# An expert's first weights split in the last four turns of attention instead of the last turn and the routing

### What does this kernel compute?

```python
mask = q_bucket[:, :, :, None] == k_bucket[:, :, None, :]      # 2 x 8 heads, 768 keys, width 64
attn = softmax(where(mask, scale * q @ k.T, -1e9));  x = attn @ v   # x: 1536 x 512
noisy = x @ w_gate + log1p(exp(x @ w_noise)) * noise           # routing: the best 2 of 8 experts
out[tok] += weight * (relu(x[tok] @ w1[e]) @ w2[e])            # w1: 512 x 1024, w2: 1024 x 512
h = out @ w_in;  result = (h - tanh(h)) @ w_out                # 512 x 2048, 2048 x 512
```

### Which lines change?

The first two pieces of expert 0 are loaded at the start of attention. Turns 4 to 7 are written out instead of looped, and each of them splits one piece of expert 0: its first half at tile 5 and its second half at tile 11. The third piece is loaded ahead of the head pair of turn 6 and the fourth ahead of the head pair of turn 7. Before, the last turn split two pieces, a half each at tiles 5, 7, 9 and 11, and the other two were split after the last turn.

```diff
+    SPLIT_FROM = ITERS - 4
...
             body(0, True, False)
-            with eng.Fori(1, ITERS - 1) as it:
+            with eng.Fori(1, SPLIT_FROM) as it:
                 body(it, False, False)
-            body(ITERS - 1, False, True)
+            for it in range(SPLIT_FROM, ITERS):
+                body(it, False, it == ITERS - 1)
...
             load_head(1, 0)
             load_head(1, 1)
-            with sp.Fori(2, ITERS) as it:
+            load_piece(0)
+            load_piece(1)
+
+            def load_pair(it):
                 load_head(it, 0)
                 load_v(it - 1, 0)
                 load_head(it, 1)
                 load_v(it - 1, 1)
-            load_v(ITERS - 1, 0)
-            load_v(ITERS - 1, 1)
...
+            with sp.Fori(2, SPLIT_FROM + 2) as it:
+                load_pair(it)
...
             sp.wait_ge(x_sem, PAIRS // 2)
             store_rows(0, NT)
-            for n in range(4):
-                load_piece(n)
+            load_piece(2)
+            load_pair(SPLIT_FROM + 2)
+            load_piece(3)
+            load_pair(SPLIT_FROM + 3)
+            load_v(ITERS - 1, 0)
+            load_v(ITERS - 1, 1)
...
-                    if last and r % 2 and r >= 5:
-                        split_piece(0, (r - 5) // 4, (r - 5) // 2 % 2)
+                    if isinstance(it, int) and it >= SPLIT_FROM and r % 6 == 5:
+                        split_piece(0, it - SPLIT_FROM, r // 6)
...
-            for c in range(2, 4):
-                for half in range(2):
-                    split_piece(0, c, half)
```

More of the change, by code:

```diff
@@ L373, in _, with load_piece @@
             load_v(0, 1)
+            def load_piece(n):
+                after(sp, w_sem, 2 * n - 2)
+                src = w_source(n // 4, n % 4)
+                sp.dma_start(w_raw[:, n % 2, :].rearrange("p (c f) -> p c f", f=src.shape[2]), src).then_inc(w_in_sem[n % 2], 16)
             with nc.allow_non_contiguous_dma(reason="small gate inputs"):
```

### What does the profiler show before the change?

The page is one execution under the profiler, slowest core; times in us unless marked ns, Lnnn a source line. Parts: engine busy times, 40 slices in busy tenths (PEclk is TensorE's granted clock), DMA queues, the critical chain, the costliest instruction groups (busy, mean ns, idle before and its releaser), DMA issues.

```text
span 1007.8 us, 17376 instructions
## 1 busy us (share of the span) xinstructions
PE 922.8 (92%) x5042; PEld 751.6 (75%) x5043; DVE 427.0 (42%) x814; ACT 363.0 (36%) x788; POOL 504.9 (50%) x626
## 2 busy tenths in 40 slices
PE   4999999999998079999999999999399999999997
PEld 3777777777776068888888888887278878887886
DVE  3677777777777732222222222221253333332222
ACT  2676776776776112222222222221122222222221
POOL 5455555555556586987965554668494100000000
PEclk9999999999999579999999999999699999999999
DMA  8132232232123526876752524244431101001001
GB/s 187 33 70 50 39 71 47 39 70 47 39 74 143 176 69 213 283 269 232 253 184 83 177 84 167 97 153 156 127 126 42 43 14 50 21 1 42 1 1 42
DMA packets 101901, 101.12 MB, mean 100 GB/s; under 512 B 69664, under 2 KB 69664, under 8 KB 101344
## 3 DMA queue, kind: packets, MB, share of 16 engines
q1 hardware_dynamic: 90112, 72.74, 24.1%
q0 software_dynamic: 4400, 14.42, 4.7%
q10 hardware_dynamic: 7344, 13.37, 3.8%
HBM read 78.24 MB, written 22.28 MB: 100 GB/s over the span
## 4 chain that ended last, share of the span: by engine, by line
PE 62%; DVE 5%; issue 2%; ACT 1%; DMA 1%; POOL 1%; DVEq 0%; ACTq 0%; POOLq 0%
PE h_ps L1194 5%; PE h_ps L1196 5%; PE h_ps L1195 5%; PE y_ps L1241 5%; PE y_ps L1242 5%; PE y_ps L1243 5%; PE d_ps L1294 4%; PE d_ps L1296 4%; PE d_ps L1295 4%; PE g_ps L1270 4%; PE g_ps L1272 4%; PE g_ps L1271 4%; PE ht_ps L1226 2%; PE xgt_ps L1184 1%; PE o_ps L1106 1%
## 5 line engine op out<-in xcount | busy, mean ns | idle before, releaser
L538 POOL TENSOR_TENSOR w<-w_raw,w 128x1024 fp32r<-128x1024 f32 x80 | 191.5, 2393 | 6.7
L979 DVE TENSOR_TENSOR ht_lo<-ht_ps,ht_hi 128x512 fp32r<-128x512 f32 x56 | 36.1, 686 | 242.4 <-ACT ht_hi L739 242.4
L445 POOL TENSOR_SCALAR w<-w_raw 128x1024 fp32r<-128x1024 f32 x80 | 85.9, 1074 | 92.2 <-PE y_ps L1243 70.8
L804 DVE TENSOR_REDUCE one_max<-sc_ps 128x1 f32<-128x768 f32 x96 | 91.8, 957 | 21.4 <-PE sc_ps L1085 19.0
L651 ACT ACTIVATE probs<-sc_ps,stats 128x768 f32<-128x768 f32 x96 | 95.3, 992 | 9.4 <-DVE stats L806 7.2
L1085 PE MATMUL sc_ps<-k,q 128*128 128x384 f32 x384 | 86.7, 349 | 10.2 <-POOL k L445 7.7
L1194 PE MATMUL h_ps<-w,xt_hi 128*128 x224 | 91.1, 407 | 0.1
L1241 PE MATMUL y_ps<-w,ht_hi 128*128 x224 | 88.0, 393 | 2.3 <-DVE ht_lo L979 2.3
L1196 PE MATMUL h_ps<-w,xt_lo 128*128 x224 | 88.4, 395 | 0.0
L748 ACT ACTIVATE y_sb<-y_ps 128x512 f32<-128x512 f32 x28 | 16.8, 598 | 198.8 <-PE y_ps L1243 198.8
L1195 PE MATMUL h_ps<-w,xt_hi 128*128 x224 | 88.0, 393 | 0.0
(11 more groups left out here) (164 smaller groups left out, 1776.1 us busy)
## 6 DMA issues: line engine op xcount, KB each, us to landing
w_raw<-in_moe_w SPq DMA_DIRECT2D x32, 1024.0 KB, 5.1
y_slots<-y_sb ACTq DMA_DIRECT2D x28, 256.0 KB, 2.1
x_slots<-x_sb SPq DMA_DIRECT2D x26, 256.0 KB, 3.1
q_in<-in_q SPq DMA_DIRECT2D x32, 192.0 KB, 3.2
k_in<-in_k SPq DMA_DIRECT2D x32, 192.0 KB, 3.9
xg<-x_slots ACTq DMA_DIRECT2D x23, 256.0 KB, 3.3
w_raw<-in_moe_w_in SPq DMA_DIRECT2D x4, 1024.0 KB, 4.8
w_raw<-in_moe_w_out SPq DMA_DIRECT2D x4, 1024.0 KB, 5.1
```

The costliest lines, as they stand in the source:

```text
L538: G.tensor_tensor(lo, src, hi.bitcast(F32), ALU.subtract).then_inc(w_sem, 1)
```

### How long did it take before?

| what | value |
|---|---|
| median of three runs | 1008.92 us (1007.4 to 1010.97) |
| profiled execution, its own time | 1009.51 us |
| its span | 1007.8 us |
| busy: TensorE matmul, VectorE, ScalarE, GpSimd | 92%, 42%, 36%, 50% |
| split of a half piece: copy (L445), subtraction (L538), means | 1.07 us, 2.39 us |
| load of q of one head, half of the columns (192 KB, two per head), to landing | 3.2 us |
| load of k of one head, the same | 3.9 us |

### What was predicted before the run?

The prediction saw TensorE as busiest in the last four turns and a chain of small VectorE operations bounding the routing. 1008.9 - 7.7 - 1.5 + 6 + 8 = 1013.7 us, lowered for overlap to 1012 us, range 1004 to 1018 us.

### What happened to the run time?

Run time went up by 0.67%.

The changed kernel takes 1015.95 us (median of 7 runs, 1013.85 to 1016.73); in the same measurements the kernel before takes 1010.97 us. The ratio is 1.0067, 95% interval 1.0048 to 1.0086: slower. The medians differ by 4.98 us, the ratio stands for 6.8 us, and the profiled spans differ by 1013.6 - 1007.8 = 5.8 us.

What follows compares the result with a forecast made beforehand.

Steps and rivals of the forecast that it cites:

- The gain in the routing: Routing: VectorE's small operations stop stretching beside GpSimd's splits, on the chain that releases the experts; about 7.7 us gained.
- The gain in the last turn: Last turn: two of four splits go, each costing TensorE up to 0.82 us waiting for VectorE's copy; about 1.5 us.
- The six half pieces in the full turns: Turns 4 to 6: each half overruns GpSimd's 1.69 us gap and holds VectorE; about 1 us each, 6 us cost.
- The late heads: Next head pairs' loads, queued behind pieces that wait for splits ending turns 4 and 5, stall TensorE 4 us, twice: 8 us.
- the forecast's 225.7: Time in us when TensorE's first q tile turn of the next pair is due, counting the split's wait; 224.7 without it.
- the last step: Whole kernel: part of the waits will overlap, so the summed 1013.7 us was lowered to a forecast of 1012 us.
- The untrimmed sum: Whole kernel: 1008.9 - 7.7 - 1.5 + 6 + 8 = 1013.7 us, before any allowance for overlapping waits.
- The strongest way to the other side: Turns: loads share DMA engines, VectorE's waits are absorbed; routing's gain remains, near 1003 us. Chance of over 0.3% faster: 0.30.

### Why was the prediction right, and which of its terms were off?

The forecast was 1012 us, slower, in a range of 1004 to 1018 us; measured were 1015.95 us, against 1010.97 us for the kernel before in the same measurements, a ratio of 1.0067. The forecast stood on 1008.92 us for the kernel before, so it said 3.1 us slower; the medians say 5.0 us and the profiled spans 5.8 us.

The main cause of the slowdown: the loads of the next heads were put behind a 1 MB load of weights that may only start when a split at the end of the turn is done. They came late in turns 5 and 6, and TensorE stood. With the heads' loads put in front of the weights and all else kept, the kernel took 1005.62 us (the kernel before 1007.26 us in those measurements, ratio 0.9977), and attention's last part, from the fifth of its eight turns to its end, became 9.3 us shorter. When the same wait stayed in front of the heads but the weights went behind them, the kernel took 1003.87 us and that part was as short: the late start alone costs nothing, and the transfer in front on top of it does. The transfer in front with an early start was not run.

Term by term, by the traces:

- The gain in the routing was forecast at 7.7 us, from VectorE's small operations that stretch while GpSimd splits. It was 7.9 us (28.32 us from the last finished tiles to the first transposed tile of the experts before, 20.44 after). With the two pieces' splits in the routing cut to 8 of 1024 columns, and nothing else changed in the kernel before but a fill by ScalarE, the stage took 20.63 us and the whole kernel 1000.65 us, ratio 0.9931. The Trainium skill's page "SBUF — State Buffer", section "Who interferes with whom", says that a VectorE operation with two SBUF inputs and a GpSimd operation that reads SBUF exclude each other for a whole instruction. The trace agrees: the VectorE sum that took 2.40 us before ended at 343.19 us, right behind GpSimd's subtraction (340.74 + 2.34 = 343.08), while the 12 maxima over one input took 0.91 us beside a subtraction and 0.92 us without one. The maxima and the two subtractions in the kernel before:

```profile
333.86 2.34 POOL L538 TENSOR_TENSOR w<-w_raw,w 128x1024 fp32r<-128x1024 f32 x1
333.92 0.91 DVE L882 MAX8 top<-noisy 128x8 f32<-128x8 f32 x12
...
340.74 2.34 POOL L538 TENSOR_TENSOR w<-w_raw,w 128x1024 fp32r<-128x1024 f32 x1
```

- The gain in the last turn, of two splits fewer, was forecast at 1.5 us and was 1.2 us (the lag behind the kernel before shrinks from 14.97 to 13.79 us between the 42nd and the last of the 48 pairs of finished tiles, which is the last turn).
- The six half pieces in the full turns were forecast at 6 us. With the heads' loads in front and these six cut to 8 columns, attention's last part became 6.1 us shorter (1000.41 us in all, ratio 0.9917), 1.0 us for each half. The forecast's picture held: a small VectorE operation waits for GpSimd's 2.4 us subtraction, its copy comes late, and TensorE's transposes wait for the copy.
- The late heads were forecast at 4 us, twice; they cost 4.74 and 4.55 us. The forecast that v would land at 229 to 230 us held: it landed at 229.84. The makeup of the stall was another than forecast. TensorE came to the late loads at 226.70 us, 1 us behind the forecast's 225.7, and waited 2.20 us for k and 0.76 us for v, in all 2.96 us and not 4. The granted clock then fell to 0.50, so that the next 12 products took 2.83 us and not 1.51: 1.3 us that the forecast had not counted. Some 0.5 us of the 4.74 are in neither. Two errors went opposite ways, so the nearness of 4 us to what was measured is in part luck. The page "DMA: Bandwidth & Descriptors" of the Trainium skill, section "Queues, rings and completion order", says that each DMA engine takes a queue's descriptors in order. The trace agrees: the piece landed at 225.2 us, q, k and v behind it from 226.0 to 229.84 us, and with the order turned round they cause no wait.
- What did not hold is the last step: the sum was 1013.7 us, and 1.7 us were taken off because part of the waits would overlap. No overlap shows: TensorE's waits for VectorE's copy came to 4.3 us in 8 waits with the late heads and to 4.2 us in 8 waits without them. The changed kernel lost 13.94 us in attention's last part, gained 7.88 us in the routing and 0.26 us elsewhere: 5.8 us slower, the whole difference of the spans. The untrimmed sum said 4.8 us, and the term that it had too small was the stall, 9.3 us and not 8.

The strongest way to the other side was that the heads' loads share the DMA engines with the piece and come in time, and that the turns absorb the splits, so that only the routing's gain is left. Neither half of it came true. The first load of q, 192 KB issued 0.4 us behind the 1 MB piece, landed after it (226.0 against 225.2 us), TensorE waited for k and v in both turns, and the splits cost what they were priced at.

### What carries over to other kernels?

Before a load is moved in a queue, look at what then stands behind it: a late, large load in front of small ones that have a date makes them miss it, even when they had some 15 us of slack before. Where the date can be met with the large load behind, put it there; here that order is worth 9 us for an edit of two lines. Work taken off one chain and put on an idle share of an engine is paid for again where that engine holds up another: the splits cost 7.9 us in the routing and 6.1 us in the turns, and 1.2 us came back in the last turn, so by these terms the move itself gains only some 3 us; the two orders without the late heads measured 1005.62 and 1003.87 us against 1007.26 us for the kernel before.

### What did the runs show that was not expected?

- SyncE's issue of a load is not always short: with the piece and three of the head's loads just issued ahead of it, the issue of the fourth took 3.06 us, and v could be issued only behind it, where an issue of k took some 0.55 us without a piece ahead. It looks as if a well-filled queue holds the engine that feeds it; no run here tested that alone.
- TensorE's clock fell to the 1.2 GHz level within attention after a stall of some 3 us (granted 1.00 from 226 to 229 us, with TensorE busy for 0.80 us of it, then 0.71 and 0.50), with a mean of 0.96 from 233 to 236 us; with the heads' loads in front of the pieces it stayed at 1.00 in the same stretches. So in each of the two turns waits of some 3 us in all cost some 4.6 us.
- The delay was never caught up, although VectorE, ScalarE and GpSimd had idle time: against the kernel with the heads' loads in front it stood at 4.7 us from the first stall on, and at 9.3 us from the second one to the end of attention.
